# Attention, a dense MLP and eight routed experts in one launch: the experts' second product split by the sum instead of by columns, and the work around it reordered

### What does this kernel compute?

```
scores = q k^T / 8, masked by blocks of 64;  x = softmax(scores) v      4 x 8 heads, 576 x 64
x = x reshaped to 2304 rows of 512
h = x @ w_in;  g = max(h, 0) + log1p(exp(-|h|));  y = g @ w_out         512 -> 2048 -> 512
rows with y . w_skip <= 0 stay y; every other row goes to e = argmax(y @ w_gate), with weight p:
out = y + p * (max(y @ w1[e], 0) @ w2[e])                              8 experts, 512 -> 1024 -> 512
```

### What does the change do?

The second product's two halves of PSUM's partitions now take one half of the chunks each (`group`), over all 512 columns; VectorE adds the two halves, the second instruction waiting for the first. Only two places (`EARLY = 2`) have an early series. PE's block for no early tile stands ahead of the first tile, and the early series is two loops in a row. ScalarE closes nothing; SyncE closes experts 0 to 2, GpSimd 3 to 7. The first later tile has a semaphore of its own.

```diff
+    EARLY = 2
+    part = mag[:].rearrange("p b t -> p (b t)")[0:ROUND, 0:DM]
-        CLOSED_BY_SCALAR, CLOSED_BY_POOL = 2, 2
+        CLOSED_BY_POOL = 5
@@ SyncE
-            for p in range(SLOTS):
-                done = F // 2 if p < 2 else F
+            for p in range(EARLY):
-            close(sp, sp, range(CLOSED_BY_SCALAR, E - CLOSED_BY_POOL), "closed")
+            close(sp, sp, range(E - CLOSED_BY_POOL), "closed")
-                  .then_inc(c["later_x_loaded"], 16)
+                  .then_inc(c["later_x_loaded" if number else "later_first_loaded"], 16)
@@ PE, out_part
                 for group in range(2):
-                    chunk = 4 * half + 2 * group + i
-                    for side in range(2):
-                        last = nc.tensor.matmul(out_ps[side * ROUND:(side + 1) * ROUND, 0:DM // 2],
-                                                hT[:, half, i, group * ROUND:(group + 1) * ROUND],
-                                                w2_sb[slot][:, chunk, side * (DM // 2):(side + 1) * (DM // 2)],
-                                                start=(half == 0 and i == 0 and group == 0),
-                                                stop=(half == 1 and i == 1 and group == 1))
+                    last = nc.tensor.matmul(out_ps[group * ROUND:(group + 1) * ROUND, :],
+                                            hT[:, half, i, group * ROUND:(group + 1) * ROUND],
+                                            w2_sb[slot][:, 4 * half + 2 * group + i, :],
+                                            start=(half == 0 and i == 0), stop=(half == 1 and i == 1))
@@ PE, the order of the code
-            def early_series(p):
-                count = entry(pe, FULL_TILES, p, MOST[0])
-                with pe.If(count > 0):
-                    begins = entry(pe, FIRST_EARLY, p, MOST[0])
-                    with pe.Fori(0, count) as j:
-                        tile(begins + j, begins + j, p)
-                    if p + 1 < SLOTS:
-                        early_series(p + 1)
+            with pe.If(of_first < 1):
+                turn_rows(BLOCKS - 1, TILES - 1)
+                router_parts(BLOCKS - 1)
+                router_logits(BLOCKS - 1)
+                ranks(BLOCKS - 1)
+                pe.wait_ge(c["xT_ready"], 1)
+                turn_x(1)
             with pe.If(of_first > 0):
                 tile(0, 0, 0, routed=True)
                 with pe.If(of_first > 1):
                     with pe.Fori(1, of_first) as j:
                         tile(j, j, 0)
-                early_series(1)
-            with pe.If(of_first < 1):
-                (the same block)
+                of_second = entry(pe, FULL_TILES, 1, MOST[0])
+                with pe.If(of_second > 0):
+                    with pe.Fori(0, of_second) as j:
+                        tile(of_first + j, of_first + j, 1)
@@ ScalarE
-            close(act, nc.scalar, range(CLOSED_BY_SCALAR), "closed")
@@ VectorE, early_places
+                step.then(nc.vector.memset(early[:, 0, EARLY:E], 0.0))
@@ VectorE, finish
-                for side in range(2):
-                    columns = slice(side * (DM // 2), (side + 1) * (DM // 2))
-                    last = nc.vector.scalar_tensor_tensor(result[:, columns], out_ps[side * ROUND:(side + 1) * ROUND, 0:DM // 2],
-                                                          rows[:, DM + 1:DM + 2], rows[:, columns], ALU.mult, ALU.add)
-                last.then_inc(c["result_ready"], 1)
+                nc.vector.scalar_tensor_tensor(part, out_ps[0:ROUND, :], rows[:, DM + 1:DM + 2], rows[:, 0:DM],
+                                               ALU.mult, ALU.add).then_inc(c["part_ready"], 1)
+                dve.wait_ge(c["part_ready"], g + 1)
+                dve.sem_inc(c["waited"], 1)
+                nc.vector.scalar_tensor_tensor(result, out_ps[ROUND:2 * ROUND, :], rows[:, DM + 1:DM + 2], part,
+                                               ALU.mult, ALU.add).then_inc(c["result_ready"], 1)
@@ VectorE, before the later series
-            dve.wait_ge(c["later_x_loaded"], 16 * AHEAD)
+            dve.wait_ge(c["later_first_loaded"], 16)
```

More of the change, by code:

```diff
@@ L733, in rest @@
     result = flat[0:ROUND, EF:EF + DM]
+    part = mag[:].rearrange("p b t -> p (b t)")[0:ROUND, 0:DM]
     with late:
-        names = ("x_loaded", "later_x_loaded", "x_turned", "xT_ready", "hidden_ready", "h_ready", "h_turned", "hT_ready", "x_copied",
-                 "out_ready", "result_ready", "result_stored", "result_free", "waited")
+        names = ("x_loaded", "later_first_loaded", "later_x_loaded", "x_turned", "xT_ready", "hidden_ready", "h_ready", "h_turned", "hT_ready", "x_copied",
+                 "out_ready", "part_ready", "result_ready", "result_stored", "result_free", "waited")
         c = {n: sem("c_" + n) for n in names}
@@ L815, in _ @@
                 sp.dma_start(early_rows[:, number, :], x_sorted[bass.ds(first, ROUND), :]).then_inc(c["x_loaded"], 16)
-            for p in range(SLOTS):
-                done = F // 2 if p < 2 else F
+            for p in range(EARLY):
                 with sp.If(entry(sp, FULL_TILES, p, MOST[0]) > 0):
-                    sp.wait_ge(s["hidden_ready"], LAST + done)
+                    sp.wait_ge(s["hidden_ready"], LAST + F // 2)
                     load_w1(p, w1_loaded)
-                    sp.wait_ge(s["g_used"], LAST + done)
+                    sp.wait_ge(s["g_used"], LAST + F // 2)
                     load_w2(p, w2_loaded)
             store_rows(BLOCKS - 1)
-            close(sp, sp, range(CLOSED_BY_SCALAR, E - CLOSED_BY_POOL), "closed")
+            close(sp, sp, range(E - CLOSED_BY_POOL), "closed")
             sp.wait_ge(s["tally_ready"], 3)
@@ L1143, in _ @@
                 turn_x(1)
+            with pe.If(of_first > 0):
+                tile(0, 0, 0, routed=True)
+                with pe.If(of_first > 1):
+                    with pe.Fori(1, of_first) as j:
+                        tile(j, j, 0)
+                of_second = entry(pe, FULL_TILES, 1, MOST[0])
+                with pe.If(of_second > 0):
+                    with pe.Fori(0, of_second) as j:
+                        tile(of_first + j, of_first + j, 1)
             pe.wait_ge(s["tally_ready"], 3)
@@ L1254, in load_ahead @@
             def load_ahead(number, g):
-                act.wait_ge(c["later_x_loaded"], 16 * (number + AHEAD))
+                act.wait_ge(c["later_x_loaded"], 16 * (number + 1))
                 act.wait_ge(c["result_ready"], g + 1)
@@ L1307, in _ @@
                     load_ahead(number, tile)
-            act.wait_ge(c["later_x_loaded"], 16 * (later_tiles + AHEAD))
+            act.wait_ge(c["later_x_loaded"], 16 * (later_tiles + 1))
             act.sem_inc(c["waited"], 1)
@@ L1565, in _ @@
                 with dve.Fori(0, later_tiles) as number:
-                    dve.wait_ge(c["later_x_loaded"], 16 * (number + 2))
+                    dve.wait_ge(c["later_x_loaded"], 16 * (number + 1))
                     dve.sem_inc(c["waited"], 1)
```

### Where does the old version spend its time?

The page is one execution under the profiler, slowest core; times in us unless marked ns, Lnnn a source line. Parts: engine busy times, 40 slices in busy tenths (PEclk is TensorE's granted clock), DMA queues, the critical chain, the costliest instruction groups (busy, mean ns, idle before and its releaser), DMA issues.

```text
span 716.1 us, 13197 instructions
## 1 busy us (share of the span) xinstructions
PE 683.1 (95%) x4114; PEld 532.3 (74%) x4114; DVE 430.7 (60%) x1048; ACT 404.4 (56%) x990; POOL 162.5 (23%) x226
## 2 busy tenths in 40 slices
PE   7999999999979999999999999999999999998694
PEld 4565656565568998888988998899888888764352
DVE  5776767676636576567657765776577667723011
ACT  3676767676756556556655666556566655432121
POOL 2867676767620000001001000100020001002011
PEclk9999999999999999999999999999999999999898
DMA  9455755553220000200010010002000100295250
GB/s 203 106 157 135 198 135 150 138 156 104 67 86 1 2 0 4 87 1 10 34 54 2 6 54 34 0 0 85 2 12 0 45 0 3 92 389 157 62 206 25
DMA packets 79473, 53.76 MB, mean 75 GB/s; under 512 B 61192, under 2 KB 64264, under 8 KB 79424
## 3 DMA queue, kind: packets, MB, share of 16 engines
q1 hardware_dynamic: 75872, 50.47, 23.8%
q0 software_dynamic: 1872, 1.59, 0.8%
q10 hardware_dynamic: 1680, 1.08, 0.6%
HBM read 41.18 MB, written 16.28 MB: 80 GB/s over the span
## 4 chain that ended last, share of the span: by engine, by line
PE 62%; DVE 4%; issue 2%; DMA 1%; ACT 1%; ACTq 0%; DVEq 0%; POOL 0%; POOLq 0%
PE hidden L939 9%; PE rows_out L952 9%; PE rows_out L950 9%; PE hidden L941 9%; PE hidden L940 9%; PE rows_out L951 9%; PE hidden L1045 3%; PE rows_out L1062 3%; PE turned_y L977 1%; DMA softplus_done<-x_sorted 1%; DVE log L1335 1%; DVE g L1336 1%; PE rows_out L1054 1%; PE misc L986 1%; DVE series L1332 1%
## 5 line engine op out<-in xcount | busy, mean ns | idle before, releaser
L939 PE MATMUL hidden<-x_parts,w_in_high 128*128 (+1 forms) x384 | 132.4, 345 | 2.3 <-DVEq L1338 2.3
L1162 ACT ACTIVATE mag<-hidden 128x384 f32<-128x384 f32 x96 | 47.1, 491 | 150.7 <-PE hidden L941 150.6
L941 PE MATMUL hidden<-x_parts,w_in_low 128*128 (+1 forms) x384 | 129.4, 337 | 0.0
L940 PE MATMUL hidden<-x_parts,w_in_high 128*128 (+1 forms) x384 | 129.3, 337 | 0.0
L889 POOL DMA_INDIRECT x_sorted<-y,slot x18 | 20.5, 1136 | 416.3 <-DVE slot L1387 412.6
L952 PE MATMUL rows_out<-w_out_high,g_low 128*128 128x512 f32 x288 | 114.1, 396 | 0.0
L950 PE MATMUL rows_out<-w_out_high,g_high 128*128 128x512 f32 x288 | 113.6, 395 | 0.4 <-DVE g_low L1345 0.4
L951 PE MATMUL rows_out<-w_out_low,g_high 128*128 128x512 f32 x288 | 113.4, 394 | 0.0
L939 PEld LDWEIGHTS hidden<-x_parts,w_in_high 128*128 128x128 f32 x384 | 72.1, 188 | 10.4 <-DVEq L1338 3.7
L444 ACT ACTIVATE probs<-scores,neg_max 128x128 f32<-128x128 f32 (+3 forms) x128 | 67.0, 529 | 20.8 <-DVE neg_max L520 16.5
L266 POOL TENSOR_SCALAR probs<-probs,inverse 128x128 f32<-128x128 f32 (+3 forms) x128 | 65.6, 531 | 52.0 <-DVE inverse L541 52.0
(11 more groups left out here) (175 smaller groups left out, 1072.8 us busy)
## 6 DMA issues: line engine op xcount, KB each, us to landing
whole_w<-in_moe_w_dram SPq DMA_DIRECT2D x12, 1024.0 KB, 11.3
x_heads<-x_pair SPq DMA_DIRECT2D x16, 288.0 KB, 2.1
x_raw<-x_heads SPq DMA_DIRECT2D x6, 768.0 KB, 5.6
out_dram<-y SPq DMA_DIRECT2D x6, 768.0 KB
q_nat<-in_q_dram SPq DMA_DIRECT2D x32, 128.0 KB, 2.7
v_nat<-in_v_dram SPq DMA_DIRECT2D x32, 128.0 KB, 2.4
stage<-in_moe_w_in_dram SPq DMA_DIRECT2D x8, 512.0 KB, 3.7
stage<-in_moe_w_out_dram SPq DMA_DIRECT2D x8, 512.0 KB, 3.8
```

Of the source, the lines that this page charges most:

```text
L939: nc.tensor.matmul(o, win["high"][:, k, cols], high, start=(k == 0), stop=False)
L940: nc.tensor.matmul(o, win["high"][:, k, cols], low, start=False, stop=False)
L941: last = nc.tensor.matmul(o, win["low"][:, k, cols], high, start=False, stop=(k == K - 1))
```

### What were the times without the change?

| | |
|---|---|
| median of 3 runs | 716.71 us (716.70, 716.71, 718.56) |
| the profiled execution | 717.81 us, of it 716.1 us span |
| PE busy in the span | 683.1 us, 95% |
| the seven expert tiles, from the first product to the last | 630.50 to 707.9 us |
| granted PE clock over the span | 0.988 of full |

### What happened to the run time?

The edit saved 1.0% of the run time.

The changed kernel takes 709.35 us (median of 708.80, 708.99, 709.71, 711.08), the kernel before 716.71 on the same chip: a ratio of 0.9897, 95% interval 0.9879 to 0.9915, 7.4 us less. 708.7 was forecast, with 704.0 to 713.0 as range. The profiled execution took 708.8 us, of it 707.2 span, 8.9 less than the span before.

The account below looks back on a forecast made before the run. PE, busy 95% of the span, was taken as the bound, losing time to holes and half clock in the last 90 us; -2.07 - 1.7 - 5.35 - 2.8 - 1.7 + 4.5 + 0.4 + 0.7 = -8.0 gave 708.7, range 704.0 to 713.0.

Parts of the forecast that it names:

- the prediction's own signs: Wrong if the second product's stretches differ from 1.29 and 2.16 us, or PE loses over 2 us at one place.
- C: Second product split by the sum: each stretch 0.21 us longer, three a tile, seven tiles, +4.5 us.
- A: ScalarE closes nothing: second tile's 2.07 us hole and 1.7 us of half clock go, -3.8 us.
- B: PE's code in a row: hole before the first later tile shrinks to 0.45 us, -5.35, and -2.8 of clock.
- The term for the small holes: PE's longer sequencer lead covers most of the 0.22, 0.30 and 1.19 us holes and a late turn: -1.7.
- R1: Rival: the 0.21 us in each second-product stretch is a fixed start, its term is 0, time 704.2; chance 0.13.
- D: VectorE's result from two 512-column instructions takes 1.36 us, +0.4 on the end's path, at most +0.6.
- E: GpSimd closes five, delaying the first store; PE waits +0.7 us at the third tile's second product, between 0 and +2.4.
- R2: Rival: the late early store leaves PE idle about 2.4 us and the clock falls again, 712.1; chance 0.13.

Follow-up runs that it names:

- by columns: The changed kernel with the second product and VectorE's result split by columns again, as before the change: 713.99 us, ratio 0.9951.
- ScalarE closing two: The changed kernel with ScalarE closing two experts again, SyncE three and GpSimd three: 708.08 us, ratio 0.9864.
- GpSimd three: The changed kernel with GpSimd closing three experts and SyncE five: 706.28 us, ratio 0.9846.
- GpSimd two: The changed kernel with GpSimd closing two experts and SyncE six: 706.80 us, ratio 0.9849.
- the 1.90 us of one half: The changed kernel with both groups of the second product added into the same half of PSUM's partitions, one VectorE instruction making the result: 727.03 us, ratio 1.0124.
- order alone: The kernel before with PE's code in the changed order and early series for two places, nothing else: 714.45 us, ratio 0.9967.
- three unrun loops: The changed kernel with three loops of one tile, never run, between the early and the later series: 715.40 us, ratio 0.9973.
- best version: The changed kernel with GpSimd closing three, the first store issued ahead of them, and two PE register loads between its first two tiles: 705.17 us, ratio 0.9822.

### Why was the prediction right, and where it was not?

The direction was right and the time near, 708.7 for 709.35. By the prediction's own signs the account behind it was not: C's stretches have other lengths, and PE loses 3.00 us at one place. The clock was to be full up to the last tile, and was not.

**A, ScalarE's closings: right in place; the size is that of the profile, not of the time.** The second tile lost its hole and its half clock, 4.2 us in the profiled executions, of it 0.2 of lead, for 3.8 forecast. But the prediction booked it as gain, while the runs show that in the kernel before it is given back at the turn of the later rows (ratio 1.0022), and that with short closings on GpSimd it is worth 1.3 us, not clear of noise. The gain needs B and a short closing.

**B, PE's code: right, and larger than its term, but not by itself.** -8.9 us for -8.15 (-5.35 and -2.8). In the kernel before, the fourth tile took 3.1 us more than 8.47 beside its hole, where 2.8 had been taken. The longer lead was right in kind: 2.3 us at the second tile for 1.9, though not 3.0. The hole before the first later tile is 1.58 us by columns (1.5 was the bound with the old lead), and by the sum 0.76 to 1.27 in three kernels whose clock stays full (ScalarE closing two, GpSimd three, GpSimd two, each with the loads where the changed kernel has them); 0.45 had been taken. In the changed kernel it is 0, and that is not B's doing. In the four kernels by the sum whose third tile runs in part at half clock, the sequencer is 3.2 to 4.3 us ahead at the loop's end; in the four at full clock it is 2.1 to 2.7. It is not the hole before that does it: by columns, with a hole of 2.69 us at the same place but the clock full, the lead is 1.9 as without. So the half clock costs PE 1.7 us in the third tile and, by making PE slower while the sequencer goes on, hides about 1 us of the next hole; that it is the cause is a reading of these nine executions. The term for the small holes was -1.7; 0.22 and 0.30 went, and 1.19 became 0.49: -1.2. What the prediction lacked is that the order needs the shorter code: by itself it gave 2.4 us.

The rule from the Trainium skill, "Runtime: NRT & Kernel Launch", section "Instruction fetch mechanics", that code is fetched ahead in sequence, is borne out: 3.66 us for a jump over three tiles' code, 0.34 over one.

**C, the second product: the failed step.** "I read it so: ... the first and the last have no partner" is wrong; the term was +4.5 and is 0. A quarter of the changed kernel, in windows that end earlier and earlier, shows when its instructions begin (the windows end at 638.97, 639.32 and 639.52 us):

```profile
638.94 0.65 PE L1061 MATMUL rows_out<-whole_w,x_raw 128*64 128x512 f32 x2
638.94 0.65 PE L1061 MATMUL rows_out<-whole_w,x_raw 128*64 128x512 f32 x2
638.94 1.08 PE L1061 MATMUL rows_out<-whole_w,x_raw 128*64 128x512 f32 x4
```

Two instructions have begun by 638.97, no third by 639.32, and all four by 639.52: they go in pairs, one in each half, from the first on. By columns it is the same (two by 659.63 in the earlier trace rows's quarter at 659.60). No instruction is without a partner. What is left over, 0.21 us beyond 0.109 for every 256 columns, is the same for 4, 8, 16 and 32 instructions and for widths of 128, 256 and 512 columns: a fixed part at the end of each stretch. Whether PE's work or only the profile's view of it holds that part stays open; it costs the change nothing. R1 had this, with a chance of 0.13. That the halves do work side by side is shown by the 1.90 us of one half. What the split by the sum does bring, the prediction had only as "lead": 32 instructions fewer a tile, which with the columns put back cost 0.54%, in jumps and lead, not in the product.

**D: mis-sized.** 0.74 and 0.75 us and a gap of 0.15, 1.64 for the 1.36 taken (512 columns from PSUM are not on the line through 256 and 384). From PE's last matmul to the last store it is 2.79 us for 2.11: +0.7 on the end's path for +0.4, above the bound of 0.6. The end still came sooner, since the last store landed 2.1 us after its issue where it had taken 3.3; why stays open.

**E, GpSimd's five closings: right mechanism, wrong size.** +0.7 was taken, 0 to 2.4 the bounds; it was 3.0 and 1.7 of half clock, 4.8 in the table. "Two take 1.17 us, so three more are 1.76" took the price of closings whose register loads had been done while GpSimd still sorted. From the fourth on each costs 1.3 us, and the store behind them waits for its own. R2 was this, with the clock. The first tile ended at 642.42 us, where the prediction had it, but by the late start and not by C. The first later tile's own semaphore, put at 0.6 us, was tested by no run.

So C (-4.5 against its term) and E (+4.1) cancelled each other, and that is luck: R1 and R2, two rivals of 0.13 each, came true together. The time was forecast well for a sum of which two terms were off by more than half of the gain. The forecast's own range, 706.3 to 711.0, is not the sum of the bounds given either: downwards A, B and E leave no more than 1 us, 707.7.

The clock: at half for 3.4 us after the 3.00 us hole. Over all profiled executions, the expert tiles show this after holes of 2 us and more:

```
half clock behind it     2.07, 2.27, 3.00, 3.37, 3.48, 3.56, 4.23, 4.81, 5.80, 6.22
full clock behind it     2.20, 2.46, 2.50, 2.69, 2.73, 3.18
```

It stayed full after all shorter holes, the longest of 1.88 us. The runs of kernels with holes of 2 us and more scatter more (order alone: 712.3 to 717.7; three unrun loops: 713.6 to 719.8) than those of the best version, without (704.8 to 705.9). So the 1.7 us after a hole of 2 to 3 us seem to come in some executions and not in others. The mean granted clock of each execution fits this (order alone: 0.994 at 712.3 us, 0.989 and 0.988 at 717.7), but where it fell in them is not on record.

### What carries over to other kernels?

Where PE runs through branches, count code: a jump over a tile's code or more can cost 2 to 5 us of waiting and perhaps the clock behind it, and whether a given jump does so changes when any code ahead of it changes its length. A step taken off one engine's path has to be paid for on another's, so price the queue of that engine beyond the instructions that it had prepared ahead, and ask what is late next before booking the gain. Look at the terms of a sum that came out right one by one: here two large errors hid each other. And before a duration is split into a fixed part and one by size, look at when the single instructions begin, not at merged lines.

### What did the runs show of the hardware?

- The same columns in 4, 8 or 16 matmul instructions of float32 take the same time within 0.01 us, and in 8, 16 or 32 within 0.03 us, down to 128 columns each.
- Matmuls that write 64 partitions of PSUM each work fully side by side in its two halves: 1.08 us against 1.90 in one half, for 4 instructions of 512 columns.
- PE's sequencer seems to be ahead by instructions rather than by time: with 32 instructions fewer a tile, each second-product instruction twice as wide, it was 2.3 us ahead at the end of the second tile where it was 1.9 by columns and 1.3 with the matmuls cut into four, and 3.2 to 4.3 where the clock was at half. This is a reading and not a proof.
- A branch of PE cost 0.07 to 0.47 us in most places, and 2.2 to 4.8 where its target seems not to have been fetched; a few behind the last tile took 1.1 to 1.7.
- On GpSimd three closings whose registers were loaded ahead took 1.66 us together, each further one 1.3 us.
